# Ring buffers at a pitch of 2,048 bytes and the low-half pass last, in a fused attention and two-layer feed-forward kernel

## The edit

The rings, `y_hi`, `y_lo`, `a_stack` and `out_sb` get 512 elements to a slot, 2,048 bytes, of which 500 are used as before. They are also allocated ahead of the small tensors, right behind large ones. In each product of three passes, the one on the low activations goes last, behind a wait of its own; the two on the high activations wait for the high half alone. While the high half of relu is made by ScalarE (the first 21 tiles), ScalarE makes it before the unsplit one. The special case of the very last product, whose low pass was last already, becomes the rule.

```diff
@@ -85,7 +85,36 @@
         e_hi = sb("e_hi", [128, WINDOW], fp32r)
         hi_t = sb("hi_t", [128, WINDOW], fp32)
         lo_t = sb("lo_t", [128, WINDOW], fp32)
-        a_stack = sb("a_stack", [128, 2, TOK], fp32r)
+        a_stack = sb("a_stack", [128, 2, BANK], fp32r)
+
+
+        early = ExitStack()
+        x_tok = sb("x_tok", [BLOCK, 2, QUARTERS, 4, C], fp32, early)
+        probs = sb("probs", [BLOCK, 2, 4 * 128], fp32, early)
+        scores_t = sb("scores_t", [128, 2, WIDE], fp32, early)
+        early.close()
+        leaky = sb("leaky", [128, DEPTH, BANK], fp32)
+        relu_hi = sb("relu_hi", [128, DEPTH, BANK], fp32r)
+        relu_lo = sb("relu_lo", [128, DEPTH, BANK], fp32r)
+        assert 2 * QUARTERS * 4 * C + 2 * 4 * 128 + 2 * WIDE <= 3 * DEPTH * BANK
+
+        early = ExitStack()
+        w_out1_sb = sb("w_out1_sb", [128, HIDDEN], fp32, early)
+        w_in2_sb = sb("w_in2_sb", [128, HIDDEN], fp32, early)
+        w_out2_sb = sb("w_out2_sb", [128, HIDDEN], fp32, early)
+        early.close()
+        gelu = sb("gelu", [128, DEPTH, BANK], fp32)
+        gelu_hi = sb("gelu_hi", [128, DEPTH, BANK], fp32r)
+        gelu_lo = sb("gelu_lo", [128, DEPTH, BANK], fp32r)
+        assert 3 * HIDDEN == 3 * DEPTH * BANK
+        early = ExitStack()
+        w_in1_sb = sb("w_in1_sb", [128, HIDDEN], fp32, early)
+        early.close()
+        y_hi = sb("y_hi", [128, 2, BANK], fp32r)
+        y_lo = sb("y_lo", [128, 2, BANK], fp32r)
+        out_sb = sb("out_sb", [128, 2, BANK], fp32)
+
+
         inducing_sb = sb("inducing_sb", [128, M], fp32)
         ident = sb("ident", [128, 128], fp32)
         fold = sb("fold", [128, 128], fp32)
@@ -111,33 +140,6 @@
         mass0 = sb("mass0", [SPAN, 3, QUARTERS], fp32)
         peak2 = sb("peak2", [128, GROUPS, WINDOW // SQUARE], fp32)
         mass2 = sb("mass2", [128, 3, WINDOW // SQUARE], fp32)
-
-
-        early = ExitStack()
-        x_tok = sb("x_tok", [BLOCK, 2, QUARTERS, 4, C], fp32, early)
-        probs = sb("probs", [BLOCK, 2, 4 * 128], fp32, early)
-        scores_t = sb("scores_t", [128, 2, WIDE], fp32, early)
-        early.close()
-        leaky = sb("leaky", [128, DEPTH, TOK], fp32)
-        relu_hi = sb("relu_hi", [128, DEPTH, TOK], fp32r)
-        relu_lo = sb("relu_lo", [128, DEPTH, TOK], fp32r)
-        sb("rest_of_stage1", [128, (2 * QUARTERS * 4 * C + 2 * 4 * 128 + 2 * WIDE) - 3 * DEPTH * TOK], fp32)
-
-        early = ExitStack()
-        w_out1_sb = sb("w_out1_sb", [128, HIDDEN], fp32, early)
-        w_in2_sb = sb("w_in2_sb", [128, HIDDEN], fp32, early)
-        w_out2_sb = sb("w_out2_sb", [128, HIDDEN], fp32, early)
-        early.close()
-        gelu = sb("gelu", [128, DEPTH, TOK], fp32)
-        gelu_hi = sb("gelu_hi", [128, DEPTH, TOK], fp32r)
-        gelu_lo = sb("gelu_lo", [128, DEPTH, TOK], fp32r)
-        sb("rest_of_weights", [128, 3 * HIDDEN - 3 * DEPTH * TOK], fp32)
-        early = ExitStack()
-        w_in1_sb = sb("w_in1_sb", [128, HIDDEN], fp32, early)
-        early.close()
-        y_hi = sb("y_hi", [128, 2, TOK], fp32r)
-        y_lo = sb("y_lo", [128, 2, TOK], fp32r)
-        out_sb = sb("out_sb", [128, 2, TOK], fp32)
 
         ps = ctx.enter_context(nc.psum_tensor("ps", [128, 8, BANK], fp32))
 
@@ -458,10 +460,11 @@
                             pe.wait_ge(w1_ready, f // 4 + 1)
                         if t >= 2 and f == 0:
                             pe.wait_ge(y_split, t - 1)
+                        pe.wait_ge(relu_hi_ready, t * TILES + f + 1)
+                        nc.tensor.matmul(y, w_tile(w_out1_lo, f), relu_hi[:, f % DEPTH, 0:n], start=(f == 0), stop=False)
+                        nc.tensor.matmul(y, w_tile(w_out1_hi, f), relu_hi[:, f % DEPTH, 0:n], start=False, stop=False)
                         pe.wait_ge(relu_split, t * TILES + f + 1)
-                        nc.tensor.matmul(y, w_tile(w_out1_hi, f), relu_lo[:, f % DEPTH, 0:n], start=(f == 0), stop=False)
-                        nc.tensor.matmul(y, w_tile(w_out1_lo, f), relu_hi[:, f % DEPTH, 0:n], start=False, stop=False)
-                        last = nc.tensor.matmul(y, w_tile(w_out1_hi, f), relu_hi[:, f % DEPTH, 0:n], start=False,
+                        last = nc.tensor.matmul(y, w_tile(w_out1_hi, f), relu_lo[:, f % DEPTH, 0:n], start=False,
                                                 stop=(f == TILES - 1))
                         if f == TILES - 1:
                             last.then_inc(y_ready, 1)
@@ -492,7 +495,6 @@
                     t, f = behind(i - 1, p, LAG_OUT2)
                     if exists(t):
                         out, n = ps[:, OUT_BANK[t % 2], 0:width(t)], width(t)
-                        hi_first = t == CHUNKS - 1 and f == TILES - 1
                         if t == 0 and f % 4 == 0:
                             pe.wait_ge(w2_ready, PIECES + f // 4 + 1)
                         if t >= 2 and f == 0:
@@ -500,17 +502,12 @@
                         for g in range(GROUPS):
                             if f == 0 and S2_AT[g][0] == t:
                                 pe.wait_ge(scores_turned, g + 1)
-                        if hi_first:
-                            pe.wait_ge(gelu_ready, t * TILES + f + 1)
-                        else:
-                            pe.wait_ge(gelu_split, t * TILES + f + 1)
-                            nc.tensor.matmul(out, w_tile(w_out2_hi, f), gelu_lo[:, f % DEPTH, 0:n], start=(f == 0), stop=False)
-                        nc.tensor.matmul(out, w_tile(w_out2_lo, f), gelu_hi[:, f % DEPTH, 0:n], start=False, stop=False)
-                        last = nc.tensor.matmul(out, w_tile(w_out2_hi, f), gelu_hi[:, f % DEPTH, 0:n], start=False,
-                                                stop=(f == TILES - 1 and not hi_first))
-                        if hi_first:
-                            pe.wait_ge(gelu_split, t * TILES + f + 1)
-                            last = nc.tensor.matmul(out, w_tile(w_out2_hi, f), gelu_lo[:, f % DEPTH, 0:n], start=False, stop=True)
+                        pe.wait_ge(gelu_ready, t * TILES + f + 1)
+                        nc.tensor.matmul(out, w_tile(w_out2_lo, f), gelu_hi[:, f % DEPTH, 0:n], start=(f == 0), stop=False)
+                        nc.tensor.matmul(out, w_tile(w_out2_hi, f), gelu_hi[:, f % DEPTH, 0:n], start=False, stop=False)
+                        pe.wait_ge(gelu_split, t * TILES + f + 1)
+                        last = nc.tensor.matmul(out, w_tile(w_out2_hi, f), gelu_lo[:, f % DEPTH, 0:n], start=False,
+                                                stop=(f == TILES - 1))
                         if f == TILES - 1:
                             last.then_inc(out_ready, 1)
 
@@ -518,7 +515,7 @@
                     if exists(t):
                         n = t * TILES + f
                         if f == 0:
-                            pe.wait_ge(y_split, t + 1)
+                            pe.wait_ge(y_hi_ready, t + 1)
                         if t == 0 and f % 4 == 0:
                             pe.wait_ge(w2_ready, f // 4 + 1)
                         if n < 2:
@@ -526,9 +523,11 @@
                         else:
                             pe.wait_ge(gelu_ready, n - 1)
                         h2 = ps[:, H2_BANK[n % 2], 0:width(t)]
-                        nc.tensor.matmul(h2, w_tile(w_in2_hi, f), y_lo[:, t % 2, 0:width(t)], start=True, stop=False)
-                        nc.tensor.matmul(h2, w_tile(w_in2_lo, f), y_hi[:, t % 2, 0:width(t)], start=False, stop=False)
-                        nc.tensor.matmul(h2, w_tile(w_in2_hi, f), y_hi[:, t % 2, 0:width(t)], start=False,
+                        nc.tensor.matmul(h2, w_tile(w_in2_lo, f), y_hi[:, t % 2, 0:width(t)], start=True, stop=False)
+                        nc.tensor.matmul(h2, w_tile(w_in2_hi, f), y_hi[:, t % 2, 0:width(t)], start=False, stop=False)
+                        if f == 0:
+                            pe.wait_ge(y_split, t + 1)
+                        nc.tensor.matmul(h2, w_tile(w_in2_hi, f), y_lo[:, t % 2, 0:width(t)], start=False,
                                          stop=True).then_inc(h2_ready, 1)
 
             for i in range(CHUNKS + 2):
@@ -609,8 +608,8 @@
                         act.wait_ge(h1_ready, n + 1)
                         h1, w = ps[:, h1_bank(n), 0:width(i)], width(i)
                         if n < HI_BY_ACT:
-                            nc.scalar.activation(leaky[:, p % DEPTH, 0:w], h1, ACT.Prelu, alpha=SLOPE)
-                            nc.scalar.activation(relu_hi[:, p % DEPTH, 0:w], h1, ACT.Prelu, alpha=SLOPE).then_inc(relu_ready, 1)
+                            nc.scalar.activation(relu_hi[:, p % DEPTH, 0:w], h1, ACT.Prelu, alpha=SLOPE).then_inc(relu_hi_ready, 1)
+                            nc.scalar.activation(leaky[:, p % DEPTH, 0:w], h1, ACT.Prelu, alpha=SLOPE).then_inc(relu_ready, 1)
                         else:
                             nc.scalar.activation(leaky[:, p % DEPTH, 0:w], h1, ACT.Prelu, alpha=SLOPE).then_inc(relu_ready, 1)
```

(2 more changed lines are left out.)

## The computation

```python
def mab(q, kv):                       # scale = 1 / sqrt(128)
    s = scale * (q @ kv.T)
    a = np.exp(s - s.max(-1, keepdims=True))
    a /= a.sum(-1, keepdims=True) + 1e-09
    return a @ kv

x = mab(x, mab(inducing, x))          # x: 12480 x 128, inducing: 32 x 128
h = x @ moe_w_in                      # 128 x 2048
y = np.maximum(0.01 * h, h) @ moe_w_out
h = y @ moe2_w_in
out = (h * (1.0 / (1.0 + np.exp(-1.702 * h)))) @ moe2_w_out
```

## The kernel as it stood

| | |
|---|---|
| median of three runs | 969.24 us (968.85 to 970.7) |
| the profiled execution | 969.21 us, span 967.1 us |
| TensorE (PE), matmuls | 956.9 us busy, 99% |
| TensorE, weight loads (PEld) | 779.7 us, 81% |
| VectorE (DVE) | 747.7 us, 77% |
| ScalarE (ACT) | 680.6 us, 70% |
| granted TensorE clock | full in all slices |

### Profiler output for the unedited kernel

One profiled execution on the slowest core, in us unless ns is written; L12 is line 12 of the kernel. 1 busy time (PEld: TensorE's weight loads), 2 busy tenths in 40 slices (PEclk: granted clock), 3 DMA queues, 4 the chain that ended last, 5 costly groups with the idle time before them and its releaser, 6 DMA issues.

```text
span 967.1 us, 12424 instructions
## 1 busy us (share of the span) xinstructions
PE 956.9 (99%) x4502; PEld 779.7 (81%) x4502; DVE 747.7 (77%) x1368; ACT 680.6 (70%) x1315; POOL 24.8 (3%) x43
## 2 busy tenths in 40 slices
PE   8999999999999999999999999999999999999998
PEld 6668788888788888788888788888788888888887
DVE  3679788777788777788777789777779777878764
ACT  4587686676686766686676686766686676686666
POOL 6300000000000000000000000000000000000000
PEclk9999999999999999999999999999999999999999
DMA  9200000000000000000000000000000000000000
GB/s 365 76 1 11 18 5 22 15 8 22 16 7 23 14 9 22 15 8 22 14 10 21 14 9 22 13 10 23 12 10 22 6 16 22 6 17 21 3 9 21
DMA packets 47676, 23.67 MB, mean 24 GB/s; under 512 B 43392, under 2 KB 47104, under 8 KB 47104
## 3 DMA queue, kind: packets, MB, share of 16 engines
q1 hardware_dynamic: 47184, 22.39, 8.2%
q10 hardware_dynamic: 432, 0.51, 0.2%
HBM read 10.60 MB, written 6.39 MB: 18 GB/s over the span
## 4 chain that ended last, share of the span: by engine, by line
PE 96%; ACT 2%; DVE 1%; DMA 0%; issue 0%; DVEq 0%; ACTq 0%
PE ps L507 9%; PE ps L529 9%; PE ps L508 9%; PE ps L509 9%; PE ps L530 9%; PE ps L531 9%; PE ps L462 9%; PE ps L464 9%; PE ps L481 9%; PE ps L463 9%; PE ps L342 1%; PE ps L426 1%; ACT leaky L612 1%; PE ps L352 1%; ACT relu_hi L613 1%; PE ps L373 1%
## 5 line engine op out<-in xcount | busy, mean ns | idle before, releaser
L633 ACT ACTIVATE gelu<-ps 128x500 f32<-128x500 f32 (+1 forms) x400 | 236.8, 592 | 255.1 <-PE ps L531 255.1
L815 DVE TENSOR_TENSOR gelu_lo<-gelu,gelu_hi 128x500 fp32r<-128x500 f32 (+1 forms) x400 | 270.9, 677 | 163.0 <-ACT gelu_hi L634 163.0
L804 DVE TENSOR_TENSOR relu_lo<-leaky,relu_hi 128x500 fp32r<-128x500 f32 (+1 forms) x400 | 271.2, 678 | 19.5 <-ACT relu_hi L613 6.4
L634 ACT ACTIVATE gelu_hi<-ps 128x500 fp32r<-128x500 f32 (+1 forms) x400 | 234.1, 585 | 0.0
L615 ACT ACTIVATE leaky<-ps 128x500 f32<-128x500 f32 (+1 forms) x379 | 226.1, 597 | 0.0
L802 DVE CAST relu_hi<-leaky 128x500 fp32r<-128x500 f32 (+1 forms) x379 | 155.7, 411 | 10.6 <-ACT leaky L615 10.6
L462 PE MATMUL ps<-relu_lo,w_out_hi 128*128 128x500 f32 (+1 forms) x400 | 158.2, 396 | 2.4 <-DVE relu_lo L804 2.2
L529 PE MATMUL ps<-y_lo,w_in_hi 128*128 128x500 f32 (+1 forms) x400 | 155.7, 389 | 0.1
L507 PE MATMUL ps<-gelu_lo,w_out_hi 128*128 128x500 f32 (+1 forms) x399 | 155.7, 390 | 0.0
L508 PE MATMUL ps<-gelu_hi,w_out_lo 128*128 128x500 f32 (+1 forms) x400 | 155.6, 389 | 0.0
L509 PE MATMUL ps<-gelu_hi,w_out_hi 128*128 128x500 f32 (+1 forms) x400 | 155.2, 388 | 0.0
(11 more groups left out here) (114 smaller groups left out, 595.4 us busy)
## 6 DMA issues: line engine op xcount, KB each, us to landing
x_t<-x_transposed SPq DMA_DIRECT2D x5, 960.0 KB, 14.1
a_stack<-hi_t SPq DMA_DIRECT2D x176, 15.6 KB, 1.8
a_stack<-lo_t SPq DMA_DIRECT2D x176, 15.6 KB, 1.8
w_out_sb<-w_out SPq DMA_DIRECT2D x2, 1024.0 KB, 12.3
w_in_sb<-w_in SPq DMA_DIRECT2D x2, 1024.0 KB, 13.5
out_chunks<-out_sb SPq DMA_DIRECT2D x3, 240.0 KB, 2.7
x_t<-x_transposed ACTq DMA_DIRECT2D x2, 240.0 KB, 4.3
x_t<-x_transposed SPq DMA_DIRECT2D x2, 240.0 KB, 4.0
```

The lines of the kernel that those rows point to most:

```text
L804: nc.vector.tensor_tensor(relu_lo[:, p % DEPTH, 0:w], leaky[:, p % DEPTH, 0:w], relu_hi[:, p % DEPTH, 0:w].bitcast(fp32), ALU.subtract).th ...
L815: nc.vector.tensor_tensor(gelu_lo[:, f % DEPTH, 0:w], gelu[:, f % DEPTH, 0:w], gelu_hi[:, f % DEPTH, 0:w].bitcast(fp32), ALU.subtract).the ...
```

## Timing with the edit

New time over old: 0.9944, so faster.

The changed kernel takes 964.19 us (median of ten runs, 960.54 to 969.31) against 969.53 us before (968.85 to 970.75): a ratio of 0.9944, with a 95% interval of 0.9927 to 0.9961. It is faster by 5.3 us, or 0.56%. The profiled execution of it took 962.9 us.

What follows compares the result with a forecast made beforehand. The prediction took TensorE to bound the kernel. Savings of 8.5 us from quicker matmuls and half a microsecond at the start gave 960 us, range 948 to 969.5, with chances 0.76 faster, 0.15 same, 0.09 slower.

Steps and rivals of the forecast that it cites:

- TensorE sets the time, and the order of the passes removes little: TensorE, busy 956.9 of 967.1 us, hardly waits for relu_lo; the new pass order saves a microsecond at the start at most.
- half a microsecond: At the program's start, the saving counted for products beginning before their low half exists, added to 8.5 us.
- A difference between equal triples of matmuls, read as one of alignment to 64 bytes: Triples on gelu take 0.70 or 0.67 us; ring slots at pitch 2,000 start 0, 16, 32, 48 above multiples of 64.
- Every matmul could come down to 223.3 ns, 14 us in all, of which 60% was taken: About 4,000 TensorE matmuls each save 3.5 ns from 226.8, 14 us; some may already be quick, so 8.5 us is taken.
- Slots at the same place modulo 2,048 could collide, 985 us: TensorE reads collide with neighbouring-slot writes; both ring triples per step take 0.70 us, 400 times 0.04 us more; slower: chance 0.09.

## Review

### Why the prediction was right in outcome and wrong in its cause

A step here is the ten matmuls for one slice of 128 hidden columns; each chunk of 500 tokens has 16 steps. The pace is the time from the start of one step to the start of the next. A score product is a group of matmuls of the second attention that falls into one step once in four chunks.

**The main cause.** The gain comes from where a streamed operand starts against where the weights lie, modulo 256 bytes. With the streamed operands moved by 64 bytes against the weights the changed kernel took 976.72 us, and with both moved by 64 bytes 964.67 us, as without a move (964.19 us). In the changed kernel, the tensors lying in the order in which they are allocated, the distance from the first weights to the first streamed buffer is seven weight buffers of 8,192 bytes, 49,920 for the tokens, 4,096 and 10,240 for the exponentials and three buffers of 2,048: 127,744 bytes, 499 times 256. A pitch of 2,048 keeps every slot at that distance modulo 256. The old pitch of 2,000 is 7 times 256 and 208, which puts the four slots of a ring at four places. Four measurements carry this, each against about 969 us for the kernel before (the 95% interval of each ratio leaves out 1):

| the changed kernel, with | us | ratio |
|---|---|---|
| streamed operands moved by 64 bytes against the weights | 976.72 | 1.0076 |
| streamed operands and weights both moved by 64 bytes | 964.67 | 0.9949 |
| a pitch of 2,112 bytes (a multiple of 64, not of 128) | 972.26 | 1.0033 |
| a pitch of 2,304 bytes (a multiple of 256) | 962.13 | 0.9922 |

With a pitch of 2,176 bytes, a multiple of 128 but not of 256, the kernel took 969.48 us (ratio 1.0004): no gain. Only distances of 0, 32 and 64 bytes were tried for all operands together, and only one move of both, so a still better distance isn't ruled out.

**TensorE sets the time, and the order of the passes removes little.** Right. TensorE is busy for 951.0 of 960.2 us after, 956.9 of 967.1 before. With the layout alone the kernel took 965.63 us, a ratio of 0.9958. With the order alone it took 970.76 us, 1.0018, because its mixed steps average 2.267 us for 2.261. At the start the order does save something, 0.9 us where half a microsecond was forecast: the first chunk takes 20.03 us with the order and the layout, 20.05 with the order alone, 20.95 with the layout alone and 20.96 before.

**A difference between equal triples of matmuls, read as one of alignment to 64 bytes.** This is the step that failed. The prediction read triples of 0.67 and 0.70 us in the trace before and laid the difference to the slots. That they differ by slot was right: the three matmuls on gelu take 0.675, 0.677, 0.685 and 0.684 us on average in the four slots before, and 0.674 or 0.675 in all four after. That a multiple of 64 is what counts was added without a measurement for it. With a pitch of 2,112 bytes all slots start at multiples of 64, and the kernel took 972.26 us, more than before. That the new pitch and the new distance to the weights are multiples of 256 as well as of 64 was luck.

**Every matmul could come down to 223.3 ns, 14 us in all, of which 60% was taken.** The pace was hit, in part by luck: the quick steps of the changed kernel take 2.233 us, 223.3 ns a matmul, but the triple read as 0.67 us takes 0.675 in the trace's unrounded starts, 225 ns a matmul, and the fifteen steps set against it (226.8 ns) were slower than the mean of the steady part (226.1). The share was argued from the wrong thing. In the changed kernel no kind of matmul is quick or slow; whole stretches are. 207 of 353 even steps ran at 223.3 ns a matmul and 146 at 226.7, which is no better than the mixed mean of 226.1 before. So in the profiled execution, a quicker one than the median (962.9 us for 964.19), 5.3 us came from the pace where 8.5 were forecast; in the median the whole gain was 5.3 us. The times show it too: four chunks are 64 steps, and 64 times 34 ns is 2.2 us, so a run gains or loses 2.2 us by the pace of each such stretch. Runs of the changed kernel range over 8.8 us, those of the kernel before over 1.9 us.

**Slots at the same place modulo 2,048 could collide, 985 us.** This rival, that TensorE's reads then meet the writes of ScalarE and VectorE into the neighbouring slots, fell. With all slots at the same place modulo 2,048 the changed kernel took 964.19 us, while ScalarE and VectorE wrote into the same rings; and starts that are equal modulo 256 are needed for the gain: two kinds modulo 256 gave 969.48 us.

**What the two reads have to do with each other.** A move of the streamed operands against the weights costs 12.5 us here (976.72 for 964.19), and a move of both costs nothing that can be measured (964.67). The Trainium skill, "TensorE: Matmul & The Clock Gate", section "Step-by-step: what each phase is for", gives TensorE two independent read ports on the on-chip memory, one for the streamed operand and one for the weights. The 12.5 us sit ill with two reads that are independent in time; the section says nothing of places.

**What stays open.** Why there are two even paces, 3.4 ns a matmul apart, and what picks one. In the trace of the changed kernel five of the six later score products change it and one doesn't; one change, near 165 us, comes with no hold that the trace shows. With the later score products left out (attention weights then without meaning) the pace still changed at waits that held TensorE up by 0.1 to 0.2 us, and the kernel took 956.27 us. Whether the gain could be doubled by holding the quick pace wasn't tried. No run left a weight load out; that the weights have a part rests on the move of both, which also moved the tokens and exponentials, and of what it moved beside the streamed operands only the weights are read by TensorE in every step. How the memory makes the effect wasn't tried either: the runs show addresses and times, not a mechanism.

### What to carry to other kernels

This is one kernel, with fp32r matmuls of 500 columns, and the gain was 0.56%. Where TensorE is the bound and switches weights at every matmul, try putting every streamed operand at the same place as the weights modulo 256 bytes: a ring's pitch as a multiple of 256, and its base at such a distance. Test an alignment with a second pitch and with a moved base before it is believed; here a pitch that was only a multiple of 64 gave a slower kernel, and equal starts at a bad distance were the slowest of all (976.84 us at 32 bytes, 976.72 at 64). When a kernel's times spread after a change and didn't before, look for two paces in the starts of one matmul per step.

### What the runs showed of the hardware

- A stream of fp32r matmuls of 500 columns, each with its own weight load of 128 columns, ran at one of a few even paces at the full granted clock: 223.3 and 226.7 ns a matmul at a distance of 0 to the weights modulo 256, 228.9 ns at distances of 32 and 64 bytes, with 226.7 ns there for some steps after a score product.
- With slots at two or four distances modulo 256 (pitches of 2,176 and 2,112 bytes) the pace was mixed, with means of 226.4 and 227.2 ns a matmul.
- The quick pace isn't one number: in the starts of the changed kernel's trace, 220.8 and 225.9 ns alternate from one matmul to the next, through all ten lines of a step. The Trainium skill, "TensorE: Matmul & The Clock Gate", section "Back-to-back issue gap", has N / 2.4 + 2.5 ns for an isolated matmul, an estimate of 210.8 ns for 500 columns, and lower figures for streams of matmuls with weight loads; this trace's 223.3 ns lies above both.
- In the old layout the order of three passes on the same data moved the mean step from 2.261 to 2.267 us, while TensorE's matmuls waited less for `relu_lo` (1.4 us in all for 2.2).
